# Three chained layers on one core: the expert loop's small work is re-ordered around its two matrix products

**Profiler page.** One profiled execution on the slowest core, in us unless ns is written; L12 is line 12 of the kernel. 1 busy time (PEld: TensorE's weight loads), 2 busy tenths in 40 slices (PEclk: granted clock), 3 DMA queues, 4 the chain that ended last, 5 costly groups with the idle time before them and its releaser, 6 DMA issues.

```text
span 717.3 us, 12296 instructions
## 1 busy us (share of the span) xinstructions
PE 609.7 (85%) x4588; PEld 334.1 (47%) x4588; DVE 331.1 (46%) x851; ACT 204.5 (29%) x683; POOL 112.2 (16%) x151
## 2 busy tenths in 40 slices
PE   1889999972159999999999999999998998997973
PEld 1457676751035454444445445445444545443322
DVE  5468888945754724624624724634530410001304
ACT  3549787850011131122112103103103103111103
POOL 3234450301020102012012012012011011001000
PEclk9979999995559999999999999999999999999986
DMA  9946783118540442333324223033043036116948
GB/s 267 321 141 206 206 260 98 59 62 360 226 161 1 143 175 83 118 133 147 117 74 206 73 88 120 15 146 120 0 161 121 14 147 238 70 48 238 398 210 351
DMA packets 18938, 109.76 MB, mean 153 GB/s; under 512 B 2257, under 2 KB 6993, under 8 KB 13521
## 3 DMA queue, kind: packets, MB, share of 16 engines
q1 hardware_dynamic: 12752, 96.21, 36.7%
q0 software_dynamic: 2688, 6.69, 3.4%
q10 hardware_dynamic: 3456, 6.29, 2.4%
HBM read 96.21 MB, written 12.98 MB: 152 GB/s over the span
## 4 chain that ended last, share of the span: by engine, by line
PE 71%; DVE 12%; DMA 6%; ACT 5%; issue 3%; POOL 1%; SPq 0%; DVEq 0%; ACTq 0%; POOLq 0%
PE ps L773 26%; PE ps L788 23%; DMA units<-v 3%; PE ps L687 2%; DMA vwin<-vw 2%; DVE hit L1179 2%; PE ps L581 2%; PE ps L537 2%; PE ps L564 2%; PE ps L840 2%; ACT sc L909 2%; PE ps L547 2%; DVE sc L1072 2%; ACT xT L967 1%; PE ps L574 1%
## 5 line engine op out<-in xcount | busy, mean ns | idle before, releaser
L773 PE MATMUL ps<-xT,w1s 128*128 128x384 f32 x512 | 193.5, 511 | 1.0 <-ACT xT L967 1.0
L788 PE MATMUL ps<-w2s,hT 128*128 128x512 f32 x384 | 169.4, 596 | 4.8 <-ACT hT L967 3.6
L788 PEld LDWEIGHTS ps<-w2s,hT 128*128 128x128 f32 x384 | 71.4, 190 | 92.8 <-issue 86.8
L773 PEld LDWEIGHTS ps<-xT,w1s 128*128 128x128 f32 x512 | 89.4, 191 | 46.5 <-issue 7.0
L967 ACT ACTIVATE hT<-ps 128x384 f32<-128x384 f32 x64 | 31.4, 491 | 172.5 <-PE ps L773 172.5
L909 ACT ACTIVATE sc<-sc,nmax 128x120 f32<-128x120 f32 x192 | 73.4, 387 | 8.4 <-DVE nmax L1079 8.4
L476 POOL DMA_INDIRECT xg<-x_rows,idx x24 | 27.5, 1147 | 250.2 <-DVE idx L1260 211.0
L967 ACT ACTIVATE yb<-ps 128x512 f32<-128x512 f32 x24 | 14.3, 597 | 162.0 <-PE ps L788 162.0
L1186 DVE CAST tally<-ps 128x32 f16<-128x32 f32 (+1 forms) x42 | 7.7, 183 | 81.0 <-PE ps L647 81.0
L967 ACT ACTIVATE xT<-ps 128x384 f32<-128x384 f32 x60 | 27.1, 489 | 58.3 <-PE ps L687 58.0
L1179 DVE TENSOR_TENSOR hit<-rm,piv 128x768 bf16<-128x768 f32 (+1 forms) x35 | 39.1, 1118 | 1.2
(11 more groups left out here) (227 smaller groups left out, 700.2 us busy)
## 6 DMA issues: line engine op xcount, KB each, us to landing
units<-v SPq DMA_DIRECT2D x11, 2048.0 KB, 11.9
w1s<-w SPq DMA_DIRECT2D x8, 2048.0 KB, 7.3
w2s<-w SPq DMA_DIRECT2D x8, 2048.0 KB, 7.5
vwin<-vw SPq DMA_DIRECT2D x4, 1536.0 KB, 14.7
x_rows<-xo ACTq DMA_DIRECT2D x24, 256.0 KB, 3.4
k_s<-kT SPq DMA_DIRECT2D x3, 1600.0 KB, 8.7
w<-v SPq DMA_DIRECT2D x2, 2048.0 KB, 7.9
out<-units SPq DMA_DIRECT2D x8, 512.0 KB, 4.6
```

What stands on the lines that cost most here:

```text
L773: i = mm(ps[:, 2 + fc % 2, 0:CAP], lhsT=w1s[:, c, fc * P:(fc + 1) * P], rhs=xT[:, c, :], start=c == 0, stop=c == DC - 1)
L788: i = mm(ps[:, 4 + j, :], lhsT=hT[:, fc, j * P:(j + 1) * P], rhs=w2s[:, fc, :], start=fc == 0, stop=fc == FC - 1)
```

**Starting point.**

| what | value |
|---|---|
| median of 3 runs | 716.79 us (714.69 to 721.67) |
| profiled execution: its time / its span | 719.08 us / 717.3 us |
| TensorE matmul busy | 609.7 us (85%) |
| VectorE busy | 331.1 us (46%) |
| ScalarE busy | 204.5 us (29%) |
| GpSimd busy | 112.2 us (16%) |
| GEMM1, line L773 | 512 records, 193.5 us |
| GEMM2, line L788 | 384 records, 169.4 us |

**Reference program.**

```python
def _moe_ref(x, w_gate, w1, w2):              # N 3072, D 512, E 8, F 1024
    cap = N // E                              # 384 tokens an expert
    logits = x @ w_gate
    order = np.argsort(-logits.flatten())
    for idx in order:                         # highest logit first
        tok, e = idx // E, idx % E
        if assigned[tok] >= 0 or counts[e] >= cap:
            continue
        assigned[tok] = e; counts[e] += 1
    for e in range(E):
        mask = assigned == e
        out[mask] = np.maximum(x[mask] @ w1[e], 0.0) @ w2[e]

def _moe2_ref(x, phi, w1, w2):                # soft slots: 32, 4 an expert
    logits = x @ phi
    d = softmax(logits over tokens); slot_input = d.T @ x
    slot_out = per expert: relu(slot_input[e] @ w1[e]) @ w2[e]
    return softmax(logits over slots) @ slot_out

def reference(**kwargs):
    x = local attention of q, k, v (window 16, plus sums of blocks of 32), heads joined: 3072 x 512
    return _moe2_ref(_moe_ref(x))
```

**Change tried.** The y work of an expert (turning y, its slot logits, the soft sum) is placed among the GEMM1 matmuls of the next one, with the turned y kept in the upper half of `hT`; the x of the next expert is turned behind matmuls 21 and 23 of GEMM2. The search rounds of an expert's routing begin half an expert earlier: rounds 0 and 1 stand in the GEMM2 ahead, the others in GEMM1, settling in GEMM2. The settling has fewer VectorE steps: the count at the threshold is replaced by the last search product, parts of the token table go to GpSimd (`thirds`), and the logits are struck before the list is complete. `fill` counts the results in the new order.

```diff
-R_STEPS = 51
+R_STEPS, R_MORE = 43, 1
-H_AT = {1: 5, 4: 6, 5: 7, 6: 8, 9: 9, 10: 10, 11: 11, 14: 12, 15: 13, 16: 14, 19: 15, 20: 16, 21: 17, 24: 18, 27: 19}
-Y_AT = {6: FIND}
+THIS_H = {5: 6, 7: 7, 9: 8, 12: 9, 14: 10, 16: 11, 19: 12, 21: 13, 23: 14, 26: 15, 28: 16, 30: 17}
+NEXT_H = {2: 5}
+THIS_Y = {2: TOTALS, 10: FIND}
+NEXT_Y = {15: 0, 17: 1, 19: 2, 22: 3}
+YT0, YT1, HID, YT2, YT3, PHI, TL, TE = 1, 2, (3, 7, 9, 10, 12, 13, 14, 15), 4, 5, 6, 8, 11
+Y0, Y1, XTURN, Y2 = 16, 17, (18, 19, 20, 21), 22
...
+            def thirds(k, reuse):
+
+                step = k * 5
+
+                def go(n, inst):
+                    inst.then_inc(s["third_step"], 1)
+                    pool.wait_ge(s["third_step"], step + n)
+
+                pool.wait_ge(s["slot_known"], k + 1)
+                pool.sem_inc(s["pool_passed"], 1)
+                for j, lo in enumerate((1, P, 2 * P, 3 * P)):
+                    t = g.tensor_scalar(atleast[:, j, :], slot[:, :], float(lo), None, ALU.is_ge)
+                go(1, t)
+                go(2, g.tensor_tensor(inthird[:, :, :], atleast[:, 0:TB, :], atleast[:, 1:TB + 1, :], ALU.subtract))
+                go(3, g.tensor_tensor(inthird[:, 0, :], inthird[:, 0, :], atleast[:, TB, :], ALU.add))
+                if reuse:
+                    pool.wait_ge(s["ids_found"], k)
+                for hv in range(2):
+                    go(4 + hv, g.tensor_tensor(tok3[:, :, :, hv], view(inthird, 0, [[1, TT], [TT, TB]]),
+                                               view(tokid, hv, [[2, TT], [0, TB]]), ALU.mult))
+
...
+            def slot_logits(out_yT):
+                pe.wait_ge(s["drained"], out_yT)
                 for c in range(DC):
                     for j in range(TB):
-                        i = mm(ps[32 * j:32 * j + 32, 0, 0:P], lhsT=phis[:, c, :], rhs=xT[:, c, j * P:(j + 1) * P],
+                        i = mm(ps[32 * j:32 * j + 32, 0, 0:P], lhsT=phis[:, c, :], rhs=hT[:, DC + c, j * P:(j + 1) * P],
...
+            def experts(k, first, search, settle, ahead, last=False):
 
                 def fl(n):
-                    return fill(k, n, f)
-
-                if search:
-                    route(k + 1, 0)
-                if not f:
-                    after(fl, k, search)
-                elif search:
-                    route(k + 1, 1)
-                    route(k + 1, 2)
-                pe.wait_ge(s["rows_in"], k * 48 + 48)
-                turned(xg, 0, 1, None if f else fl(4))
-                turned(xg, 1, 0, None if f else fl(5))
-                if search:
-                    route(k + 1, 3)
-                turned(xg, 2, 1, fl(6))
-                turned(xg, 3, 0, fl(7))
-                if not f:
-                    pe.wait_ge(s["drained"], fl(8))
-                    turn_logits(fl(5))
-                if search:
-                    route(k + 1, 4)
+                    return fill(k, n)
+
+                def hid(fc):
+                    return fc + 5 if first else fl(HID[fc])
+
                 pe.wait_ge(s["w1_in"], k * 16 + 16)
-                pe.wait_ge(s["drained"], fl(9))
                 for fc in range(FC):
-                    if fc == 2 and not f:
-                        turn_exps(k - 1)
                     if fc >= 2:
-                        pe.wait_ge(s["drained"], fl(fc + 9 if fc < 4 else fc + 10))
+                        pe.wait_ge(s["drained"], hid(fc - 2))
                     for c in range(DC):
+                        if fc == 0:
+                            pe.wait_ge(s["drained"], c + 1 if first else fill(k - 1, XTURN[c]))
                         i = mm(ps[:, 2 + fc % 2, 0:CAP], lhsT=w1s[:, c, fc * P:(fc + 1) * P], rhs=xT[:, c, :],
                                start=c == 0, stop=c == DC - 1)
                         n = fc * DC + c + 1
                         if c == DC - 1:
                             i.then_inc(s["filled"], 1)
-                        if n == 14 and not f:
-                            soft_sum(fl(13))
-                        if n in H_AT and (search if H_AT[n] < AT_TAU else settle):
-                            route(k + 1, H_AT[n])
+                        if n in NEXT_H and search and not first:
+                            route(k + 1, NEXT_H[n])
+                        if n == 3 and not first:
+                            turn_y(0, fill(k - 1, Y2))
+                            turn_y(1, fill(k - 1, Y2))
+                        if n == 5 and not first:
+                            turn_y(2, fl(YT0))
+                            turn_y(3, fl(YT1))
+                        if n == 7 and not first:
+                            slot_logits(fl(YT3))
+                        if n == 9 and not first:
+                            turn_logits(fl(PHI))
+                        if n == 17 and not first:
+                            turn_exps(k - 1)
+                        if n == 19 and not first:
+                            soft_sum(fl(TE))
+                        if n in THIS_H and search:
+                            route(k + 1, THIS_H[n])
+                        if n == 24 and settle and not search:
+                            route(k + 1, AT_TAU)
                 pe.wait_ge(s["w2_in"], k * 16 + 16)
-                pe.wait_ge(s["drained"], fl(19))
-                if not f:
+                if not first:
                     pe.wait_ge(s["soft_added"], k)
                 for j in range(TB):
                     for fc in range(FC):
+                        if j == 0:
+                            pe.wait_ge(s["drained"], hid(fc))
                         i = mm(ps[:, 4 + j, :], lhsT=hT[:, fc, j * P:(j + 1) * P], rhs=w2s[:, fc, :],
                                start=fc == 0, stop=fc == FC - 1)
                         n = j * FC + fc + 1
                         if fc == FC - 1:
                             i.then_inc(s["filled"], 1)
-                        if n in Y_AT and settle:
-                            route(k + 1, Y_AT[n])
+                        if n in THIS_Y and settle:
+                            route(k + 1, THIS_Y[n])
+                        if n in NEXT_Y and ahead:
+                            route(k + 2, NEXT_Y[n])
+                        if n == 21 and settle:
+                            pe.wait_ge(s["rows_in"], (k + 1) * 48 + 48)
+                            turn_x(0, None if first else fl(TE))
+                            turn_x(1, None if first else fl(TL))
+                        if n == 23 and settle:
+                            turn_x(2, fl(XTURN[0]))
+                            turn_x(3, fl(XTURN[1]))
                         if last and j > 0 and fc == 1:
                             last_turn(j - 1)
                         if last and j > 0 and fc == 4:
                             last_score(j - 1)
-
+                if ahead:
+                    route(k + 2, 4)
+
+            for n in range(6):
+                route(1, n)
+            pe.wait_ge(s["rows_in"], 48)
+            turn_x(0, None)
+            turn_x(1, None)
+            turn_x(2, 1)
+            turn_x(3, 2)
+            experts(0, True, True, True, True)
+            with pe.Fori(1, E - 3) as k:
+                experts(k, False, True, True, True)
+            experts(E - 3, False, True, True, False)
+            experts(E - 2, False, False, True, False)
+            experts(E - 1, False, False, False, False, True)
             last_turn(TB - 1)
             last_score(TB - 1)
...
+            def take_y(n, c):
+                drain(n, hT[:, DC + c, :], ps[:, c % 2, 0:CAP])
...
+                if first:
+                    for c in range(DC):
+                        take_x(c + 1, c)
+                    for fc in range(FC):
+                        take_hidden(fc + 5, fc)
+                else:
+                    take_y(fl(YT0), 0)
+                    take_y(fl(YT1), 1)
+                    take_hidden(fl(HID[0]), 0)
+                    take_y(fl(YT2), 2)
+                    take_y(fl(YT3), 3)
+                    drain(fl(PHI), lT[R, :], ps[R, 0, 0:P])
+                    take_hidden(fl(HID[1]), 1)
+                    drain_logits(fl(TL))
+                    take_hidden(fl(HID[2]), 2)
                     soft_exps(k - 1)
-                    drain_logits(fl(10))
-                for fc in range(FC):
-                    if fc == 2 and not f:
-                        drain_exps(fl(13))
-                    drain(fl(fc + 11 if fc < 2 else fc + 12), hT[:, fc, :], ps[:, 2 + fc % 2, 0:CAP], True)
+                    take_hidden(fl(HID[3]), 3)
+                    drain_exps(fl(TE))
+                    for fc in range(4, FC):
+                        take_hidden(fl(HID[fc]), fc)
                 for j in range(TB):
-                    drain(fl(20 + j), yb[:, j, :], ps[:, 4 + j, :])
+                    if j == TB - 1 and not last:
+                        for c in range(DC):
+                            take_x(fl(XTURN[c]), c)
```

(203 more changed lines are left out.)

90 lines of the change are left out of this document (32 added, 58 removed).

**After the run.** New time over old: 0.9583, so faster.

The changed kernel takes 687.86 us (median of 4 runs, 681.69 to 688.74) against 716.43 us before (median of 4, 714.69 to 721.67): ratio 0.9583, 95% interval 0.9541 to 0.9625, or 28.6 us less. The profiled execution took 688.74 us with a span of 687.0 us, 30.3 us less than the profiled one before.

A forecast was written before the change was run, and what follows sets the result against it. TensorE was taken to set the pace from first routing to last expert (busy 54.17 of 56.50 us in a middle expert). 15 + 0.5 (first expert's hidden-chunk wait) + 3.5 - 2.5 = 16.5 us off 716.8: 700 us, range 692 to 709.

The forecast's parts named there:

- The direction: Whole kernel: chance 0.88 faster by over 1%, 0.09 within 1%, 0.03 slower by over 1%.
- TensorE's waits at the handover: Between the two matrix products: waits for hidden chunk, y chunk, comparisons and turned y vanish, 2.1 us per expert, about 15 us.
- The cost of more interruptions: In the matmul streams: small groups interrupt at more places, about 0.3 us per expert, 2 to 3 us lost in all.
- the work itself is moved, not saved: Experts' stretch: the change can win only TensorE's idle time there; the y work and x turns merely change place.
- The earlier token list: Ahead of expert 0: shorter settling, with one-hot parts on GpSimd, brings the list forward by about 3.5 us.
- in the shadow of the rows: Ahead of expert 0's x turns: two search rounds roughly hidden in the 8.75 us the rows take, so 3.5 us kept.
- The way to lose, rows arriving behind matmul 21 of GEMM2: Next expert's rows 4 us late at seven boundaries; with dearer interruptions, near 728 us; slower by over 1% has chance 0.03.
- The tail: After the last expert: it waits for that expert and should shift with it; no size of its own.

**Why the prediction was wrong.**

The direction was right, the size was not: 700 us was forecast (692 to 709), 687.86 us were measured, a gain of 28.6 us instead of 16.5 us.

- **Main cause of the gain: the handover between experts.** With both the y work and the x turns put back between the two matrix products, and the new routing kept, the kernel took 711.15 us: 23.3 of the 28.6 us were gone. Over the six experts compared below, that run was 21.4 us longer than the changed kernel; with the y work put back alone it was 16.4 us, with the x turns alone 5.7 us.
- **TensorE's waits at the handover, forecast at 15 us for seven boundaries: right.** Over six experts (from the turn of the slot logits in expert 1 to that in expert 7) its idle time fell from 14.2 to 1.3 us, 12.9 us, or 15 us for seven at the same rate. Some luck is in the number: a wait of 1.3 us in five experts for the copied slot logits, which the forecast left out, went too, and a new one of 1.3 us for the token table came.
- **The cost of more interruptions, forecast at plus 2.5 us: this step failed, in its sign.** The forecast held that the change can win only TensorE's idle time, and that "the work itself is moved, not saved". In time that was wrong: over the same six experts TensorE's busy time fell by 8.8 us (317.98 to 309.16). With the placement alone undone it was back at 317.04 us, so 7.9 us of it are the placement. 8.8 us won in place of 2.5 us lost is 11.3 of the 12 us by which the forecast missed; the others nearly cancel. Six transposes in the stream delay the next matmul by 0.66 us; alone, between waits, the same six hold the engine for 0.87 to 0.93 us. The forecast read the busy time of groups that stood alone as their price, and added a price for moving them. The Trainium skill, "TensorE: Matmul & The Clock Gate", section "Step-by-step: what each phase is for", states that a single isolated matmul cannot hide its drain while in a stream the drain overlaps the next one's fill; the trace agrees, with these 0.87 to 0.93 us against 0.66 us.
- **The clock at the start of expert 0: missing from the forecast, about 2.8 us.** Before, GEMM1's first ten records were done after 6.8 us, mostly at half the granted clock; after, in 3.77 us. The runs put this down to a pause of 0.47 us for ScalarE's last copy between the x turns and GEMM1. With that pause alone taken out of the kernel before, GEMM1's first eight records went from 5.76 to 2.97 us and expert 0 took 3.3 us less in the one trace; the whole time, 712.55 us against 714.63 us, cannot tell it from no change. How much of the 2.8 us is the pause and how much the moment at which the clock happened to rise stays open: from the first turn it took 3.1 us in that run and 9.7 us in the kernel before, but 4.6 and 8.3 us in two others without and with the pause. That the two search rounds ahead of the turns mended it is not shown: 26 extra transposes in the idle time ahead of the rows, which did not fill all of it, left GEMM1 at half clock.
- **The earlier token list, forecast at 3.5 us: too large.** From the last search product to the list it went from 12.2 to 11.1 us. VectorE's part did shrink, but four comparisons of 24 elements a partition moved to GpSimd took 4.17 us, and the list waited for GpSimd 2.7 us longer than for VectorE. With 0.8 us from the search rounds and 0.2 us from list to GEMM1 the start of expert 0 won 2.2 us. The two search rounds were not quite in the shadow of the rows either: the last rows came in at 202.2 us, and the x turns began behind the rounds at 204.06 us.
- **The way to lose, rows arriving behind matmul 21 of GEMM2: did not occur.** No wait for the rows shows in the experts' stretch after. It was not far off: the last rows of an expert came in 1.5 to 2.3 us before the first turn that reads them.
- **The tail: shifted with the last expert, as forecast,** and got 1.3 us longer. TensorE's granted clock in it was 0.82 against 0.86 before; no run shows the cause.

Put together, from GEMM1 of expert 0 to the last GEMM2 TensorE's idle time fell from 17.5 to 1.6 us and its busy time from 419.45 to 407.81 us (about 2.8 us of that is the clock). That is 27.6 us; with 2.2 us ahead of it and 1.3 us lost in the tail it makes 28.5 us. The two profiled spans differ by 30.3 us because attention, whose code is the same, happened to be 1.8 us shorter in the one after.

**What to carry to other kernels.**

When a chain of small products with copies between them stands between two long matmul streams, count two things: the engine's waits, and the unhidden end of every group that stands alone. Both shrank here when the groups were spread among the long stream (idle time by 12.9 us, busy time by 8.8 us over six experts), so the price of a group there is the delay of the next matmul, not the busy time of the lone group. Look also at the few tenths of a microsecond between a warm-up (here the turns) and the first long stream: per-chunk waits in place of one for all chunks went with 3.3 us here in one trace, for an edit of a few lines; the median moved by 2.1 us, not clear of noise.

**What the runs showed of the hardware that was not expected.**

- A pause of 0.47 us between x turns and GEMM1 went with a granted clock of half for 5.9 us of GEMM1; without the pause the clock was full during the first matmuls. All five kernels profiled without the pause did this (first ten GEMM1 records in 3.6 to 4.1 us); both with it did not (6.1 and 6.8 us). One trace of each was taken.
- Sixteen f32 transposes, run one behind the other right after 24 bf16 products, were followed by a full granted clock (1.00 at 197 to 198 us). It was at 0.50 again from 200 us on, behind ten more transposes and ahead of 1.74 us of waiting for rows.
- A GpSimd comparison of 128x24 uint32 against a constant took 1,056 ns, while a GpSimd subtraction of 128x72 f32 took 514 ns.
